# SyncE's read of expert 0's table entries before its pad wait, GpSimd's store of tile 0 before its pads, and MLP block 0 in steps of 1, 1, 2, 2 slices

### Which function is being tuned?

```python
def reference(...):
    x = attention(q, k, v)          # 4 x 8 heads, 768 positions, window 128 and 4 sink columns -> 3072 x 512
    h = np.maximum(x @ w_in, 0.0)   # 512 -> 2048
    x = h * h @ w_out               # 2048 -> 512
    logits = x @ w_gate             # 8 experts, each token goes to the largest
    e_idx = np.argmax(logits, axis=1)
    for e in range(8):
        mask = e_idx == e
        h = np.maximum(x[mask] @ w1[e], 0.0)
        out[mask] = gate_w[mask, None] * eom[mask, e, None] * (h @ w2[e])
```

### What does the change do?

```diff
 def hidden_steps(first):
     if first:
-        return [(0, 1), (2,), (3,)] + [(j, j + 1) for j in range(4, NJ, 2)]
+        return [(0,), (1,)] + [(j, j + 1) for j in range(2, NJ, 2)]
     return [(j, j + 1) for j in range(0, NJ, 2)]
...
             sp.wait_ge(table_ready, 1)
             pad(sp, 0, pad_first)
+            n, first = expert_table(sp, 0)
             sp.wait_ge(pad_first, 16)
             sp.wait_ge(row_out, 16 * QB * NB)
...
-            n, first = expert_table(sp, 0)
             with sp.Fori(0, n) as i:
...
             pool.wait_ge(table_ready, 1)
+            store_y(0)
             for e in range(1, E):
                 pad(pool, e, pad_out)
-            store_y(0)
             pool.wait_ge(row_out, 16 * QB * NB)
             load_weights(2)
...
-                    late = lead == 0 and i == 0
+                    late = lead == 0 and i == 0 and len(js) > 1
                     if more and not late:
                         scores(n + 1, 2, after)
```

### What did one profiled run look like?

The page is one execution under the profiler, slowest core; times in us unless marked ns, Lnnn a source line. Parts: engine busy times, 40 slices in busy tenths (PEclk is TensorE's granted clock), DMA queues, the critical chain, the costliest instruction groups (busy, mean ns, idle before and its releaser), DMA issues.

```text
span 1098.7 us, 18093 instructions
## 1 busy us (share of the span) xinstructions
PE 1077.3 (98%) x5820; PEld 934.6 (85%) x5821; DVE 688.2 (63%) x1608; ACT 546.3 (50%) x1304; POOL 284.4 (26%) x448
## 2 busy tenths in 40 slices
PE   7989999999999999999999999999999999999998
PEld 5879899999989889989989989987788887788886
DVE  5788877876877876787786763655646222834222
ACT  5667664655564665465556443443645222733222
POOL 4623232423332332242333230104122000310010
PEclk9999999999999999999999999999999999999999
DMA  8434212221312131222131104325765111821110
GB/s 207 127 127 156 71 49 67 83 66 45 92 56 65 55 95 45 75 73 66 45 104 44 50 30 172 113 70 204 259 229 191 47 39 41 287 85 39 48 36 32
DMA packets 43914, 103.94 MB, mean 95 GB/s; under 512 B 10303, under 2 KB 17343, under 8 KB 43841
## 3 DMA queue, kind: packets, MB, share of 16 engines
q1 hardware_dynamic: 29184, 52.38, 16.3%
q0 software_dynamic: 11632, 39.62, 9.9%
q10 hardware_dynamic: 3024, 11.01, 3.2%
HBM read 87.75 MB, written 16.29 MB: 95 GB/s over the span
## 4 chain that ended last, share of the span: by engine, by line
PE 91%; DVE 5%; ACT 1%; DMA 1%; issue 1%; SPq 0%; POOL 0%; DVEq 0%; ACTq 0%; POOLq 0%
PE triple L791 23%; PE triple L805 23%; PE triple L1006 14%; PE triple L983 13%; PE double L715 3%; PE triple L762 3%; PE double L993 2%; PE triple L750 2%; PE double L820 2%; PE triple L727 1%; PE triple L961 1%; PE triple L993 1%; PE double L813 1%; DVE wset L1327 1%; PE double L741 1%
## 5 line engine op out<-in xcount | busy, mean ns | idle before, releaser
L791 PE MATMUL triple<-xthi,wset 128*128 128x384 f32 x1024 | 289.5, 342 | 0.7 <-DVE xtlo L1415 0.5
L805 PE MATMUL triple<-wset,h2hi 128*128 128x512 f32 x768 | 249.0, 406 | 0.0
L791 PEld LDWEIGHTS triple<-xthi,wset 128*128 128x128 f32 x1024 | 188.2, 188 | 6.0 <-DVE xtlo L1415 3.3
L1006 PE MATMUL triple<-wset,eht 128*128 128x512 f32 x672 | 175.0, 402 | 0.0
L791 PE MATMUL triple<-xtlo,wset 128*128 128x384 f32 x512 | 173.2, 338 | 0.0
L983 PE MATMUL triple<-wset,ext 128*128 128x512 f32 x672 | 166.6, 397 | 0.0
L805 PEld LDWEIGHTS triple<-wset,h2hi 128*128 128x128 f32 x768 | 137.7, 190 | 22.9
L1134 ACT ACTIVATE r<-triple 128x384 f32<-128x384 f32 x128 | 62.3, 486 | 183.9 <-PE triple L791 183.7
L805 PE MATMUL triple<-wset,h2lo 128*128 128x512 f32 x384 | 152.2, 396 | 0.0
L983 PEld LDWEIGHTS triple<-wset,ext 128*128 128x128 f32 x672 | 124.1, 188 | 25.6
L1006 PEld LDWEIGHTS triple<-wset,eht 128*128 128x128 f32 x672 | 122.0, 189 | 25.3 <-issue 0.5
(11 more groups left out here) (194 smaller groups left out, 1628.6 us busy)
## 6 DMA issues: line engine op xcount, KB each, us to landing
raw_qk<-qk SPq DMA_DIRECT2D x55, 454.0 KB, 3.3
stage<-w_exp POOLq DMA_DIRECT2D x48, 512.0 KB, 5.6
xg<-expert_rows SPq DMA_DIRECT2D x29, 257.0 KB, 2.7
raw_v<-v SPq DMA_DIRECT2D x55, 128.0 KB, 2.3
mlp_stage<-w_mlp ACTq DMA_DIRECT2D x13, 512.0 KB, 4.0
stage<-w_exp SPq DMA_DIRECT2D x8, 512.0 KB, 6.6
stage<-w_exp ACTq DMA_DIRECT2D x8, 512.0 KB, 3.7
raw_vs<-vs SPq DMA_DIRECT2D x8, 256.0 KB, 3.0
```

The lines of the kernel that those rows point to most:

```text
L791: mm = pe.matmul(up[j % 2][:, 0:BT], w_in[:, a, j // 2, c, P * (j % 2):P * (j % 2) + P], xt[par][b][:, c, :], start=c == 0 and (a, b) == P ...
L805: mm = pe.matmul(acc[q][:, :], h2[a][:, j % 2, P * q:P * q + P], w_out[:, b, j, :], start=j == 0 and (a, b) == PASSES[0], stop=j == NJ - 1 ...
L1006: mm = pe.matmul(yps[:, :], eht[a][:, P * c:P * c + P], w2[par][:, b, c, :], start=c == 0 and (a, b) == PASSES[0], stop=c == FC - 1 and (a ...
```

### How fast was the old version?

| | |
|---|---|
| time, median of 3 runs | 1100.84 us (1100.43 to 1104.41) |
| profiled execution | 1100.15 us, span 1098.7 us |
| PE busy | 1077.3 us (98%) |
| DVE / ACT / POOL busy | 688.2 / 546.3 / 284.4 us |
| chain that ended last | PE 91%, DVE 5%, ACT 1%, DMA 1%, issue 1% |
| mean granted TensorE clock | 0.998 |

### What happened to the run time?

New time over old: 1.0022, so close to no change.

The changed kernel took 1104.40 us, median of 22 runs (1101.66 to 1107.25), the kernel before 1101.54 us, median of 22 (1099.53 to 1104.41). The ratio is 1.0022, with a 95% interval of 1.0014 to 1.0030: 2.4 us slower (0.0022 of 1101.5; the two medians differ by 2.9 us), clear of noise and within half a per cent. It lies above the range that was forecast.

A forecast was written before the change was run, and what follows sets the result against it. TensorE was taken to bound both places but for short holes; block 0's -2, the table's -1.4 and slot 3's +2.9 us summed to -0.5 us, 1100.3 us, with a range of 1097.3 to 1103.0 us.

The forecast's parts named there:

- GpSimd's pads, forecast 2.3 us later: At the table: tile 0's store goes first and needs `yrow`, so all seven pads move by about 2.3 us.
- a wait of 2.9 us at slot 3: At slot 3's transpose: its rows come 2.3 us later, wanted 1.4 us sooner, slack 0.9 us; new wait about 2.9 us.
- the sum: Whole kernel: block 0's -2, the table's -1.4 and slot 3's +2.9 give -0.5 us, 1100.3 us.
- the way to the other side: Slot 3's longer hole and block 0's first-step hole each pull the clock down, 1.5 us each, for 1103.3 us.
- the term of 2 us: Block 0: covering slice 3's hole, less the hole opened in the first step, gains about 2 us.
- The old hole: Block 0, slice 3's step, 67 to 70 us: covering it returns about 2 us idle and 1.5 us slow clock.
- the new hole: Block 0's first step: the third score product waits for VectorE and ScalarE with no up product over it, estimated 1.7 us.
- SyncE's earlier read: At the table: register reads leave the path after SyncE's pad, slot 2's rows are asked for sooner, gaining about 1.4 us.

### Why was the prediction wrong?

**Main cause.** The kernel became slower because GpSimd's first tile store was put ahead of its pads. The store needs `yrow`, which VectorE made 2.1 us after the table, so GpSimd stood idle meanwhile, and its pads, expert 2's weight loads and tile 1's store all came later: the last pad was issued 11.9 us after SyncE's own pad and not 9.1 us after it. SyncE waits for all pads before it asks for slot 3's rows (the first tile of expert 1), and TensorE waited 3.01 us for them, then ran at a granted clock of 0.58 at 774 to 777 us. With the store alone put back the ratio to the kernel before went from 1.0022 to 0.9978; with the store ahead as the only change it was 1.0026. The other two parts of the change are no loss: both together, with the store put back, are those 0.9978.

**GpSimd's pads, forecast 2.3 us later, and a wait of 2.9 us at slot 3.** This mechanism was right, and so was the size of the wait, 3.01 us. In the trace's own time the last pad came 2.35 us later; counted from SyncE's own pad, which came 0.4 us sooner, it is 2.8 us. That it is the wait for the pads that opens that hole was shown by letting SyncE wait for expert 1's pad alone: the wait at slot 3 vanished.

**The step that failed is the sum, which left out the clock behind a hole.** The forecast added -2, -1.4 and +2.9 us and kept the slow clock for the way to the other side, priced at 1.5 us for each of two holes (1103.3 us, which its own range, up to 1103.0 us, left out). It fell behind both. At slot 3 it cost 1.65 us, from the transposes to the next tile's first hidden transposes (9.18 us against 7.53); with the hole partly filled by unread products the same stretch took 7.58 us. In block 0 the term of 2 us came to 1.0 us, and the clock is a part of that, as said below. The sum with the measured terms is -1.0 - 1.6 + 3.1 + 1.65 = +2.1 us, against 2.4 us measured and -0.5 us forecast. That the idle time brings the clock down was shown by filling both holes with unread products: the clock stayed at 1.00 and the kernel took about 1.5 us less than the changed one by the ratios (1.0008 against 1.0022), in intervals that overlap a little. A smaller part of the distance is the base: the forecast added to 1100.84 us, the median of three runs, and the median of 22 is 1101.54 us.

**Block 0, forecast to gain 2 us, gained 1.0.** The old hole (0.75 us busy of 3 us) and its stretch at 0.57 did go, and the new hole was sized well (1.51 us waiting for ScalarE's exponentials and 0.38 us after, for an estimated 1.7). What was mis-sized is the balance: a slow stretch went, and another came in its place. At a mean clock of 0.57 over 4 us, 1.7 us of full clock were lost before, and at 0.74 and 0.69 over 3 us each, 1.7 us are lost now. The profile of before had shown at 70 us what a hole of 2.2 us does; the forecast counted that for the hole that went, and not for the one that came. It also took TensorE for the only limit there: with the new hole filled by unread products and the clock at 1.00, the way from slice 0 to slice 6 was only 0.5 us shorter (37.72 us against 38.18), because TensorE then waited 0.87 us for VectorE's keys in the next step. So half of the missing 1.0 us is shown to be the clock of the new hole; for the other half no run singles out a cause. The new steps as the only change gave 0.9990 (0.9981 to 1.0000).

**SyncE's earlier read, forecast to gain 1.4 us: the number came in part by luck.** The stretch to slot 2's transposes is 1.6 us shorter, but the read gave only part of it. Slot 2's rows (the last tile of expert 0) were asked for 3.5 us after SyncE's pad and not 4.4 us after, 0.9 us sooner where 1.4 was forecast; the rest is that they landed in under 3.7 us where it had been 4.4, which the forecast did not have. That second part varies without the change: with only block 0's steps changed, the rows landed in 3.2 us and TensorE waited 0.32 us for them, where the trace of before has 1.46. The read alone was not run, so what it is worth by itself is not shown. With the store put back, it and block 0 together give 2.4 us below the kernel before, and block 0's steps alone 1.1 us.

**What the forecast did not see is a second limit 10 us behind the first.** With the wait for the pads narrowed to expert 1's, slot 3's rows were in time and the kernel was still 1.0024: tile 1's store, behind 4 MB of weight loads on GpSimd's queue, took 11.9 us to land, VectorE waited 7.3 us for it, and TensorE 3.56 us for VectorE. With the weight loads also moved behind that store the kernel reached 0.9979, with GpSimd's first store still ahead of the pads. In the changed kernel this limit costs nothing more, since the hole at slot 3 comes first and no wait for VectorE follows in TensorE's timeline there. The Trainium skill, "DMA: Bandwidth & Descriptors", section "Queues, rings and completion order", says that each DMA engine goes round between the queues it has work for, while descriptors of one queue are taken in the order of their ring. By that rule a transfer from SyncE should pass a crowd on GpSimd's queue that GpSimd's own store cannot pass, and the traces agree: in the changed kernel, with 365 to 420 GB/s moved at 768 to 777 us, SyncE's rows landed in 6.4 us and GpSimd's store in 11.7 us.

### What carries over to other kernels?

An early operation in an in-order queue is moved ahead only as far as its operand is ready: here a wait of 2.1 us and a store of 1.3 us put first, on an engine that is busy 26% of the time, cost 4.8 us at the end beside the other two parts, and 2.9 us as the only change, because others waited for what stood behind it. Price every hole that a change opens in TensorE together with the stretch behind it, from a stretch of the same trace that shows what the clock did after a hole, and ask whether another engine is the next limit there: a faster TensorE then only waits for it. Look at a wait that is to be removed in more than one trace, since its length can vary without any change. When one wait is taken away and the time does not move, follow the chain again before the theory is dropped: the next limit may share the same origin.

### What did the runs show of the hardware?

- The granted clock did not follow the length of the hole alone. It fell to 0.57 behind 2.2 us at 67 us in the kernel before, to 0.69 to 0.74 behind 1.5 and 0.4 us in block 0's first step, to 0.58 behind 3.01 us, and to 0.50 at 785 to 790 us behind the 3.56 us that TensorE waited where SyncE no longer waited for all pads; it stayed at 1.00 behind 1.46 us at slot 2 before, and behind 2.04 us at slot 3 with the store moved alone. The Trainium skill, "TensorE: Matmul & The Clock Gate", section "What's actually happening", has two levels, 1.2 and 2.4 GHz. The traces agree: those 5 us at 0.50 of full speed are the lower level, and the means between 0.50 and 1.00 are stretches in part at either.
- Reading one value from SBUF into a register and turning it into a pad's address is what stands between two pads on GpSimd, 0.63 to 1.16 us of the 1.4 us from pad to pad, more than the 0.54 us of the issue itself; SyncE's two reads of the table took 1.45 us in the kernel before (754.47 to 755.93 us).
